# One matmul with eight columns in place of two with four, for the end magnitudes of a chunk

### What is the reference?

```python
mag = np.sqrt(a_re * a_re + a_im * a_im)
scale = np.minimum(mag, 0.999) / (mag + 1e-06)
a_re_n, a_im_n = (a_re * scale, a_im * scale)
for t in range(S):
    ar, ai = (a_re_n[:, :, t, :, None], a_im_n[:, :, t, :, None])
    new_re = ar * S_re - ai * S_im
    new_im = ar * S_im + ai * S_re
    kv = np.einsum('bhd,bhe->bhde', k[:, :, t], v[:, :, t])
    S_re, S_im = (new_re + kv, new_im)
    y[:, :, t] = np.einsum('bhd,bhde->bhe', q[:, :, t], S_re)
x = y, as 3072 x 384
h = x @ moe_w_in;   x = np.maximum(0.01 * h, h) @ moe_w_out
h = x @ moe2_w_in;  out = np.where(h > 0, h, np.exp(np.minimum(h, 0)) - 1) @ moe2_w_out
```

### What was edited?

The rows of `endmag` are doubled to eight columns: `member` holds 1 in rows 0 to 47 of its first half and in rows 48 to 95 of its second, and 0 elsewhere, and the product with it (`parted`) keeps one head of each pair in each half. `pick` loses the axis of the head in the pair, and one matmul with eight columns writes the eight columns that two matmuls with four columns wrote. GpSimd makes `member`, and `pick` in two selects in place of one; the engines wait for ten constants.

```diff
-        rootd, endmag = sb("rootd", [D2, 2, 3, HP]), sb("endmag", [D2, 2, HP])
+        rootd, endmag = sb("rootd", [D2, 2, 3, HP]), sb("endmag", [D2, 2, 2, HP])
+        member, parted = sb("member", [D2, 2, HP]), sb("parted", [D2, 2, HP])
...
-        pick = sb("pick", [D2, 2, 2, D])
+        pick = sb("pick", [D2, 2, D])
...
-            act.wait_ge(const_ready, 8)
+            act.wait_ge(const_ready, 10)
...
                 step(vec.tensor_tensor(x[:, 1], end_of, x[:, 0], ALU.mult))
-                step(vec.tensor_tensor(x[:, 2], x[:, 1], x[:, 0], ALU.mult))
+                vec.tensor_tensor(x[:, 2], x[:, 1], x[:, 0], ALU.mult)
+                step(vec.tensor_tensor(parted[:], x[:, 1].unsqueeze(1).broadcast_to([D2, 2, HP]), member[:], ALU.mult))
                 if m >= 2:
                     dve.wait_ge(phase_t, m - 1)
-                vec.scalar_tensor_tensor(endmag[:, m % 2], x[:, 2], 3.0, x[:, 1], ALU.subtract,
-                                         ALU.mult).then_inc(endmag_ready, 1)
+                vec.scalar_tensor_tensor(endmag[:, m % 2], x[:, 2].unsqueeze(1).broadcast_to([D2, 2, HP]), 3.0, parted[:],
+                                         ALU.subtract, ALU.mult).then_inc(endmag_ready, 1)
...
-            dve.wait_ge(const_ready, 8)
+            dve.wait_ge(const_ready, 10)
...
             gp.memset(pick[:], 0.0).then_inc(pool_chain, 1)
-            pool.wait_ge(pool_chain, 3)
+            gp.memset(member[:], 1.0).then_inc(pool_chain, 1)
+            pool.wait_ge(pool_chain, 4)
...
+            gp.affine_select(out=member[:, 0], in_=member[:, 0], compare_op=ALU.is_ge, fill=0.0, base=D - 1,
+                             pattern=[[0, HP]], channel_multiplier=-1).then_inc(const_ready, 1)
+            gp.affine_select(out=member[:, 1], in_=member[:, 1], compare_op=ALU.is_ge, fill=0.0, base=-D,
+                             pattern=[[0, HP]], channel_multiplier=1).then_inc(const_ready, 1)
             gp.affine_select(out=pick[:], in_=pick[:], compare_op=ALU.not_equal, fill=-0.5, base=0,
-                             pattern=[[-D, 2], [0, 2], [-1, D]], channel_multiplier=1).then_inc(const_ready, 1)
+                             pattern=[[0, 2], [-1, D]], channel_multiplier=1).then_inc(pool_chain, 1)
+            pool.wait_ge(pool_chain, 5)
+            gp.affine_select(out=pick[:], in_=pick[:], compare_op=ALU.not_equal, fill=-0.5, base=-D,
+                             pattern=[[0, 2], [-1, D]], channel_multiplier=1).then_inc(const_ready, 1)
...
                 pe.wait_ge(endmag_ready, m + 1)
-                for r in range(2):
-                    ins = mm(ang_bank(m)[0:D2, E + r * HP:E + (r + 1) * HP], pick[:, r].rearrange("d a e -> d (a e)"),
-                             endmag[:, m % 2], start=True, stop=True)
-                ins.then_inc(phase_t, 1)
+                mm(ang_bank(m)[0:D2, E:E + H], pick[:].rearrange("d a e -> d (a e)"),
+                   endmag[:, m % 2].rearrange("d r p -> d (r p)"), start=True, stop=True).then_inc(phase_t, 1)
...
-            pe.wait_ge(const_ready, 8)
+            pe.wait_ge(const_ready, 10)
```

### What did one profiled run look like?

The page is one execution under the profiler, slowest core; times in us unless marked ns, Lnnn a source line. Parts: engine busy times, 40 slices in busy tenths (PEclk is TensorE's granted clock), DMA queues, the critical chain, the costliest instruction groups (busy, mean ns, idle before and its releaser), DMA issues.

```text
span 1050.3 us, 18053 instructions
## 1 busy us (share of the span) xinstructions
PE 1014.9 (97%) x6974; PEld 911.2 (87%) x6974; DVE 677.2 (64%) x1333; ACT 577.7 (55%) x1093; POOL 2.8 (0%) x17
## 2 busy tenths in 40 slices
PE   2889999999999999999999999999999999999998
PEld 1779999988888888888888899999999999999997
DVE  6999988877777777777663376545445444444443
ACT  7998877776666667667652365333333233332322
POOL 1000000000000000000000000000000000000000
PEclk9799999999999999999999999999999999999999
DMA  7466414222322232224200244001010010010000
GB/s 142 98 117 133 85 23 71 38 39 39 61 39 39 38 69 39 39 45 85 54 1 1 66 137 151 1 1 61 1 51 10 1 61 1 21 41 1 31 1 33
DMA packets 176043, 51.56 MB, mean 49 GB/s; under 512 B 151504, under 2 KB 172112, under 8 KB 175952
## 3 DMA queue, kind: packets, MB, share of 16 engines
q1 hardware_dynamic: 175952, 50.35, 22.5%
HBM read 40.89 MB, written 9.44 MB: 48 GB/s over the span
## 4 chain that ended last, share of the span: by engine, by line
PE 90%; DVE 4%; ACT 3%; issue 1%; DMA 1%; SPq 0%; DVEq 0%; ACTq 0%
PE ph L838 37%; PE acc L858 32%; PE even L858 5%; PE odd L970 2%; PE even L922 2%; PE odd L922 2%; PE even L930 2%; PE odd L930 2%; PE even L945 1%; PE even L958 1%; PE even L949 1%; PE even L954 1%; DMA wraw<-in_moe_w_out 1%; PE chain L870 1%; PE chain L890 1%
## 5 line engine op out<-in xcount | busy, mean ns | idle before, releaser
L838 PE MATMUL ph<-x_hi,w_hi 128*128 128x512 f32 (+2 forms) x624 | 238.8, 383 | 0.0
L838 PE MATMUL ph<-x_hi,w_lo 128*128 128x512 f32 (+2 forms) x624 | 234.8, 376 | 0.0
L838 PE MATMUL ph<-x_lo,w_hi 128*128 128x512 f32 (+2 forms) x624 | 234.4, 376 | 0.0
L362 ACT ACTIVATE gx<-ph 128x512 f32<-128x512 f32 (+2 forms) x208 | 117.7, 566 | 188.3 <-PE ph L838 188.1
L370 ACT CAST g_hi<-gf 128x512 fp32r<-128x512 f32 (+2 forms) x208 | 121.3, 583 | 155.0 <-PE even L858 129.2
L563 DVE TENSOR_TENSOR g_lo<-gf,g_hi 128x512 fp32r<-128x512 f32 (+2 forms) x208 | 134.5, 647 | 97.8 <-ACT g_hi L370 97.7
L838 PEld LDWEIGHTS ph<-x_hi,w_lo 128*128 128x128 f32 x624 | 117.1, 188 | 19.4
L838 PEld LDWEIGHTS ph<-x_hi,w_hi 128*128 128x128 f32 x624 | 117.4, 188 | 18.3 <-issue 3.6
L838 PEld LDWEIGHTS ph<-x_lo,w_hi 128*128 128x128 f32 x624 | 117.3, 188 | 15.4
L858 PE MATMUL acc<-g_hi,w_hi 128*128 128x512 f32 (+2 forms) x336 | 122.8, 366 | 0.6 <-DVE g_lo L563 0.5
L858 PE MATMUL acc<-g_hi,w_lo 128*128 128x512 f32 (+2 forms) x336 | 120.7, 359 | 0.0
(11 more groups left out here) (208 smaller groups left out, 1547.4 us busy)
## 6 DMA issues: line engine op xcount, KB each, us to landing
wraw<-in_moe_w_out SPq DMA_DIRECT2D x32, 192.0 KB
gate<-in_a_re SPq DMA_DIRECT2D x24, 192.0 KB, 4.0
gate<-in_a_im SPq DMA_DIRECT2D x24, 192.0 KB, 4.1
qk<-in_q SPq DMA_DIRECT2D x24, 192.0 KB, 3.2
qk<-in_k SPq DMA_DIRECT2D x24, 192.0 KB, 3.7
rot<-hidden SPq DMA_DIRECT2D x6, 768.0 KB, 5.8
out<-res SPq DMA_DIRECT2D x5, 768.0 KB, 4.3
wraw<-in_moe_w_in SPq DMA_DIRECT2D x48, 64.0 KB
```

The lines of the kernel that those rows point to most:

```text
L362: sc.activation(gx[:, n % 2, 0:size], ph[n % 2][:, 0:size], ACT.Exp if layer else ACT.Copy, scale=1.0 if layer else 0.01).then_inc(h_act, 1)
L838: ins = mm(ph[n % 2][:, 0:size], ws[hi][:, j, 0, kc * P:(kc + 1) * P], xs[lo][:, T % 2, kc, 0:size], start=i == 0, stop=i == KC * len(PART ...
```

### How fast was the old version?

| what | value |
|---|---|
| time, median of 3 runs | 1051.95 us (1050.8 to 1054.62) |
| profiled execution: time | 1052.07 us |
| profiled execution: span | 1050.3 us |
| granted TensorE clock, mean | 0.992 |
| TensorE busy | 1014.9 us, 97% |
| VectorE busy | 677.2 us, 64% |
| ScalarE busy | 577.7 us, 55% |
| chain that ended last | TensorE 90%, VectorE 4%, ScalarE 3% |
| all 96 records of the spreading matmuls (line 904) | 8 into `acc`, median 264 ns, and 88 into `chain`, median 226 ns |
| the last of them | 535.0 us |

### Did it help?

New time over old: 0.998, so close to no change.

The changed kernel takes 1049.35 us (median of 22 runs, 1048.09 to 1052.57) against 1051.24 us (median of 22, 1050.19 to 1054.93) for the kernel before: ratio 0.998, 95% interval 0.9972 to 0.9988. It is faster by 0.2%, 2.1 us by the ratio. The executions of most kernels here fall in two clusters with a gap of 1.4 us or more between them: 17 of 22 of the changed kernel lie in the lower one (median 1049.23 us), and 18 of 22 of the kernel before (median 1050.89 us), a difference of 1.7 us.

A forecast was written before the change was run, and what follows sets the result against it. TensorE was taken to bound the kernel where the change acts. The sum 1052.0 - 2.9 + 0.5 + 0.4 = 1050.0 us, with a little allowed for savings refilling as waits in the start, gave 1050.2 us, range 1048.3 to 1053.0.

The forecast's parts named there:

- Bound by TensorE where the change acts: From 200 to 540 us TensorE is busy for 340.00 of 340.00 us, with 16 or so of 24 chunks there.
- The price of one matmul, 0.145 us: On TensorE, one matmul fewer per chunk removes two records of 0.07 us each, about 0.145 us a chunk.
- Four more moving columns cost next to nothing: In the merged TensorE matmul, four additional columns cost next to nothing beside a weight load of 96 columns.
- Some 20 chunks on the full TensorE, 2.9 us: Some 20 chunks meet a full TensorE and save 0.145 us each: 2.9 us, all on the path setting the end.
- 0.4 us for the constants at the head of everything: At the kernel's head, GpSimd's three additional small selects, less a smaller fill, add about 0.4 us.
- 0.5 us for VectorE's instruction in the start: One more VectorE instruction per chunk, under 0.1 us each, on the chain for perhaps six starting chunks: 0.5 us; hidden later.
- The wait for VectorE does not bite late: At the last chunk VectorE writes endmag at 532.56 and TensorE uses it at 534.80, 2.1 us later: no delay.
- The way to slower: TensorE gains nothing, its spacing hidden behind the following layer matmul's weight load; the longer start stays; ends at 1053 us.

### Why was the prediction right, and where its terms were off?

The changed kernel took 1049.35 us against 1051.24, 2.1 us less by the ratio of 0.998. The main cause: each small float32 matmul costs TensorE 0.16 to 0.17 us, whatever its number of moving columns (two, four or eight), and from about 147 us on TensorE is never without work, so that each one removed shortens the kernel by nearly its whole price. This was shown by changing the number of matmuls alone. With two again, on the changed kernel's other work, the kernel took 1052.62 us in place of 1049.35, and the advantage that grew by 0.157 us a chunk over the last 16 chunks was gone (0.03 us in all). With four in place of one it took 1059.66 us, and each additional matmul had cost 0.165 us over the same chunks (the third and the fourth 0.170 us). Four matmuls of eight columns lost exactly as much there as four of two: 5.43 us against the kernel before.

The forecast of 1050.2 us is 1.8 us below the 1052.0 it started from, the median of three runs; over 22 runs that median is 1051.24 us. So the ratio was right (0.998 in both), and of the 0.85 us by which the forecast missed 1049.35 us, 0.76 us is the starting point.

- **Bound by TensorE where the change acts.** Right: from 200 to 540 us it is busy for 340.00 of 340.00 us before and after, and the advantage of a chunk is never given back after 147 us.
- **The price of one matmul, 0.145 us.** Right in kind, slightly small: by the traces 0.157 us over the last 16 chunks, and 0.144 us over the ten in the middle of them. It came from sharing the 0.29 us that four records (two matmuls) take evenly among them. The records do not share that time evenly: one matmul takes 0.11 us up to the next layer matmul, two take 0.28, four take 0.62, so the second one costs 0.17. Its two records have durations of about 0.23 us each, which overlap; durations would have given 0.46 us. The Trainium skill ("TensorE: Matmul & The Clock Gate", section "LDWEIGHTS (loading the stationary operand)") puts a weight load at its number of columns divided by 1.2, in ns, which for 96 columns is 80 ns. An estimate from that page for the two loads of one matmul is 0.16 us; the traces agree with 0.157 and 0.165 us. They agree by the distance between starts, 0.085 us for a load of 96 columns, and not by the records, which last 0.16 us each. In the kernel before, six loads of 128 columns for matmuls with a single moving column follow each other at 0.112 us, 4 to 3 as the columns. So the price goes with the columns of the weights and is no fixed one for each instruction, though no run varied them alone.
- **Four more moving columns cost next to nothing.** Right: with 32 columns per chunk in place of 8, in four matmuls each, the last 16 chunks lost the same 5.43 us to the hundredth.
- **Some 20 chunks on the full TensorE, 2.9 us.** The gross gain was nearly right, the account was not. By the traces 16 chunks gain 2.5 us in the full stretch. The start seems to charge for its matmuls too: putting one back left that kernel 1.0 us later than the changed one at 147 us, and four in place of one lost 2.1 us against the kernel before by then. But two traces with four matmuls differ by 0.8 us at that point, so how much the start contributes is not settled. The gross gain by the medians is 1052.62 - 1049.35 = 3.3 us.
- **0.4 us for the constants at the head of everything.** The delay was sized well (0.53 us). Whether all of it reaches the end is open. 0.45 us of delay alone gave a ratio of 0.9998 (0.9984 to 1.0012), and its trace had made it up by chunk 5, at 105 us, but against an execution of the kernel before that was 0.8 us above its median. The executions of both kernels have a gap in their times, and of those below it the medians are 1051.42 and 1050.85 us: the difference of 0.6 us is no less than the delay. And 1.85 us of the same delay made the kernel 2.8 us slower by the ratio (1.6 to 4.2). So the slack is small, if there is any.
- **0.5 us for VectorE's instruction in the start.** It costs 0.08 us for each chunk at its place, as estimated. Alone it gave 1052.65 us against 1051.3, ratio 1.0012 (0.9998 to 1.0027): the likeliest value is above the term, and zero is not excluded. Everything but the TensorE part of the change together gave 1.001 (1.0 to 1.0021), 1.0 us by the ratio and 1.8 us by the medians (1052.62 against 1050.86), where the sum had 0.9 us. Of the executions below the gap it is 1.6 us, and the head (0.6 us) and VectorE's instruction (0.9 us), each alone, come to nearly that. This leans to both terms being on the path and the second being too small, but it is not shown.
- **The wait for VectorE does not bite late.** Right: after the change 2.2 us lie between the start of the instruction that writes `endmag` and TensorE's use of it.
- **The way to slower**, a spacing hidden behind the weight load of the next layer matmul, did not happen: that matmul follows at 0.11 us in place of 0.29, and the kernel is faster.

The prediction's sum, 2.9 us gained less 0.9 us lost, was 2.0 us, and 2.1 us were measured by the ratio. That the two are this close is partly luck: the gain was 3.3 us by the medians and the loss 1.0 us by the ratio or 1.8 us by the medians, so both sides seem to have been sized small, and the errors cancel.

### What carries over to other kernels?

Price a small matmul on a full TensorE by how much later its neighbour starts with n+1 of them than with n, neither by its duration nor by its moving columns: here 0.16 to 0.17 us for a float32 one with 96 columns of weights. Merging two such matmuls into one wider one pays that much each time, if what prepares the operand sits on an engine with slack at that place. Compare two traces by following one instruction through all repetitions: a straight line shows a price that is paid in full, and a wandering one a stage with another limit. And look at the times of all executions, and at where the profiled one lies among them, before an offset under a microsecond is called made up or lost.

### What did the runs show of the hardware?

- One float32 matmul leaves two weight loads and two matmul records, and its cost was the same to the hundredth of a microsecond over 16 chunks with two columns as with eight.
- The starts of its weight loads are 0.085 us apart for 96 columns of weights and 0.112 us for 128, while the records of these loads last 0.16 and 0.19 us.
- TensorE's clock can fall for a short time early in an execution, near 64 us (granted clock 0.57 from 64 to 68 us). In the changed kernel, TensorE had been idle for 2.17 us before 62.20 us, but it had been idle for 2.09 us before 62.10 us in the kernel before, whose clock stayed at 1.00, and for 2.17 us in the two kernels with four matmuls, whose weight loads there stayed at full speed. From chunk 1 to chunk 3 the two with four matmuls lost 0.4 us against the kernel before, and the three traces with the fall 1.6 us each; of these, two had made up 1.1 us or more again by 147 us, and the third 0.6 us.
- The clock column of a trace can miss such a fall: with four matmuls it says 1.00 near 31 us, while weight loads of 96 columns last 280 ns there in place of 165.
